# Router lane tiles shared between VectorE and ScalarE, and the store of a visit moved behind the next visit's first activation

## What was changed

ScalarE makes in_row for the twelve odd columns: Square of (lane's place minus column number) into a new tile apart, then Relu of one minus that. VectorE makes the other twelve and all of ids. In layer 1 the store of a visit is issued by ScalarE behind the first h_hi of the next visit; the first two visits are taken out of ScalarE's loop for it, and the last store stands behind the loop. On VectorE the chores move: spare_visits from behind step 5 to behind step 7 of the first visit, late_tokens and destinations from the first visit's last two steps to behind step 7 of the second visit.

```diff
--- before.py
+++ after.py
@@ -51,6 +51,7 @@
 BY_DVE = [t for t in range(NT // B, NT) if t % 2 == 0]
 BY_ACT = [t for t in range(NT) if t not in BY_DVE]
 INV = 4
+BY_SCALAR = list(range(1, 2 * NT, 2))
 OVER = V1 - MUST
 MR = MUST * ST
 SPAN = 2048
@@ -139,7 +140,7 @@
         s_mid, s_mm, dc_mm, att_y = sem("s_mid"), sem("s_mm"), sem("dc_mm"), sem("att_y")
         c_chain, c_done, y_chain, y_read, x_done = sem("c_chain"), sem("c_done"), sem("y_chain"), sem("y_read"), sem("x_done")
         rt_tr, xt_dve, xt_act, rt_logit = (sem(n) for n in ("rt_tr", "xt_dve", "xt_act", "rt_logit"))
-        rt_chain, rt_exp, rt_ln, rt_top, rt_e2 = (sem(n) for n in ("rt_chain", "rt_exp", "rt_ln", "rt_top", "rt_e2"))
+        rt_chain, rt_exp, rt_ln, rt_top, rt_e2, rt_lanes, rt_apart, rt_same = (sem(n) for n in ("rt_chain", "rt_exp", "rt_ln", "rt_top", "rt_e2", "rt_lanes", "rt_apart", "rt_same"))
         rt_assign, rt_rank, rt_dest, rt_place, rt_inv, rt_rows, x_stored = (sem(n) for n in ("rt_assign", "rt_rank", "rt_dest", "rt_place", "rt_inv", "rt_rows", "x_stored"))
         over_chain, over_picked, over_inv, over_rows, tails = (sem(n) for n in ("over_chain", "over_picked", "over_inv", "over_rows", "tails"))
 
@@ -216,6 +217,7 @@
         dl, e2, s2 = (sb(n, [P, NT], F32, rt) for n in ("dl", "e2", "s2"))
         A, pos = (sb(n, [P, E1, NT], F32, rt) for n in ("A", "pos"))
         lo = sb("lo", [P, 2, NT], F32, rt)
+        apart = sb("apart", [P, len(BY_SCALAR), P], F32, rt)
         part = sb("part", [P, MR], F32, rt)
         rt.close()
 
@@ -568,6 +570,18 @@
             act.activation(sc[:, :, :], ez[:, :, :], ACT.Ln, bias=1.0).then_inc(rt_ln, 1)
             act.wait_ge(rt_top, 1)
             act.activation(e2[:, :], dl[:, :], ACT.Exp).then_inc(rt_e2, 1)
+
+            def same_lane(m):
+                act.wait_ge(rt_apart, m + 1)
+                act.activation(in_row[:, BY_SCALAR[m], :], apart[:, m, :], ACT.Relu, scale=-1.0, bias=1.0).then_inc(rt_same, 1)
+
+            act.wait_ge(rt_lanes, 1)
+            for m, n in enumerate(BY_SCALAR):
+                k, t = n // NT, n % NT
+                act.activation(apart[:, m, :], iotaP[:, :], ACT.Square, scale=-1.0, bias=lo[:, k, t:t + 1]).then_inc(rt_apart, 1)
+                if m >= 1:
+                    same_lane(m - 1)
+            same_lane(len(BY_SCALAR) - 1)
             for n in range(2):
                 act.sem_inc(ys_out[n], OUT_CREDIT)
 
@@ -587,9 +601,16 @@
                 act.wait_ge(y_mm[layer], g - 2 + 1 + YMM_CREDIT)
                 act.activation(HH[s % 2][:, :], pH[s % 2][:, :], ACT.Relu).then_inc(hh_done[layer], 1)
 
-            def visit1(v, j, q, another=None):
+            def store_results(v, q):
+                for n in range(2):
+                    act.wait_ge(y_copied[n], 2 * v + 2 + COPY_CREDIT)
+                act.dma_start(ys[bass.ds(v * SLOT, SLOT), :].rearrange("(t p) d -> p t d", p=P), acc[q][:, :, :]).then_inc(ys_out[q], 16)
+
+            def visit1(v, j, q, another=None, owed=True):
                 for s in range(STEPS):
                     hidden(0, step(v, s), s)
+                    if s == 0 and owed:
+                        store_results(v - 1, 1 - q)
                     if s < PIECES:
                         split_hi(0, 1 - q, v + 1, (s,))
                     if s in ROUNDS1 and another is None:
@@ -603,9 +624,6 @@
                 act.wait_ge(ys_out[q], 16 * j + OUT_CREDIT)
                 for tt in range(2):
                     act.activation(acc[q][:, tt, :], pY[tt][:, 0:XD], ACT.Copy).then_inc(y_copied[0], 1)
-                for n in range(2):
-                    act.wait_ge(y_copied[n], 2 * v + 2 + COPY_CREDIT)
-                act.dma_start(ys[bass.ds(v * SLOT, SLOT), :].rearrange("(t p) d -> p t d", p=P), acc[q][:, :, :]).then_inc(ys_out[q], 16)
 
             for half in range(2):
                 c = slice(half * HALF, (half + 1) * HALF)
@@ -616,9 +634,12 @@
                     act.activation(XH[0][r, k, c], src[r, 0:HALF], ACT.Copy).then_inc(xh_done[0], 1)
                     if k == 2:
                         act.activation(XC[0][HB:P, c], src[HB:P, 0:HALF], ACT.Copy).then_inc(xh_done[0], 1)
-            with act.Fori(0, MUST // 2) as j:
+            visit1(0, 0, 0, owed=False)
+            visit1(1, 0, 1)
+            with act.Fori(1, MUST // 2) as j:
                 visit1(2 * j, j, 0)
                 visit1(2 * j + 1, j, 1, j < MUST // 2 - 1)
+            store_results(MUST - 1, 1)
             act.wait_ge(ys_clear, 16 * (V1 - MUST))
             act.wait_ge(rt_tiles, 2)
             used = act.value_load(counts[0:1, 0:1], min_val=MUST, max_val=V1)
@@ -627,7 +648,8 @@
                 with act.Fori(MUST // 2, V1 // 2) as j:
                     with act.If(used > 2 * j):
                         for q in range(2):
-                            visit1(2 * j + q, j, q)
+                            visit1(2 * j + q, j, q, owed=False)
+                            store_results(2 * j + q, q)
             for q in range(2):
                 act.wait_ge(ys_out[q], 8 * used + OUT_CREDIT)
             act.sem_inc(layer1_out, 1)
@@ -806,11 +828,13 @@
             rlink(dve.tensor_reduce(flat24(at), d8[:, :, :, :].rearrange("p k t e -> p (k t) e"), AX.X, ALU.add))
             rlink(dve.tensor_scalar(flat24(hi), flat24(at), -(P - 1) / 2, TO_TILE, ALU.add, ALU.add))
             rlink(dve.tensor_scalar(flat24(hi), flat24(hi), TO_TILE, None, ALU.subtract))
-            rlink(dve.tensor_tensor(flat24(lo), flat24(at), flat24(hi), ALU.subtract))
+            dve.tensor_tensor(flat24(lo), flat24(at), flat24(hi), ALU.subtract).then_inc(rt_lanes, 1)
+            dve.wait_ge(rt_lanes, 1)
             tile_row = row_of[:, :, :].rearrange("p e t -> p (e t)").unsqueeze(1).to_broadcast([P, 2, MR])
             for n in range(2 * NT):
                 k, t = n // NT, n % NT
-                dve.tensor_scalar(in_row[:, n, :], iotaP[:, :], lo[:, k, t:t + 1], None, ALU.is_equal)
+                if n not in BY_SCALAR:
+                    dve.tensor_scalar(in_row[:, n, :], iotaP[:, :], lo[:, k, t:t + 1], None, ALU.is_equal)
                 dve.scalar_tensor_tensor(out=ids[:, n, :, :], in0=tile_row, scalar=hi[:, k, t:t + 1],
                                          in1=token[:, t, :].unsqueeze(2).to_broadcast([P, 2, MR]), op0=ALU.is_equal, op1=ALU.mult).then_inc(rt_place, 1)
             dve.wait_ge(rt_inv, 1)
@@ -843,6 +867,10 @@
                                         moved[:, :].unsqueeze(1).to_broadcast([P, 2 * NT, E1]), ALU.mult))
                 rlink(dve.tensor_reduce(flat24(shift), d8[:, :, :, :].rearrange("p k t e -> p (k t) e"), AX.X, ALU.add))
 
+            def token_places():
+                late_tokens()
+                destinations()
+
             def destinations():
                 rlink(dve.scalar_tensor_tensor(out=flat24(shift), in0=flat24(ixf), scalar=float(SPAN - SLOT), in1=flat24(shift), op0=ALU.mult, op1=ALU.add))
                 rlink(dve.tensor_tensor(flat24(shift), flat24(shift), flat24(late), ALU.mult))
@@ -893,7 +921,7 @@
                 dve.scalar_tensor_tensor(out=HL[s % 2][:, :], in0=pH[s % 2][:, :], scalar=0.0, in1=f32(HH[s % 2][:, :]),
                                          op0=ALU.max, op1=ALU.subtract).then_inc(hl_done[layer], 1)
 
-            def visit1(v, j, q, another=None, opening=False):
+            def visit1(v, j, q, another=None, chores=None):
                 for s in range(STEPS):
                     hidden(0, step(v, s), s)
                     if s < PIECES:
@@ -903,12 +931,8 @@
                     elif s in ROUNDS1:
                         with dve.If(another):
                             prep(0, v + 1, 1 - q, 0, ROUNDS1[s])
-                    if opening and s == STEPS - 3:
-                        spare_visits()
-                    if opening and s == STEPS - 2:
-                        late_tokens()
-                    if opening and s == STEPS - 1:
-                        destinations()
+                    if s == STEPS - 1 and chores is not None:
+                        chores()
 
                 dve.wait_ge(y_mm[0], step(v, STEPS - 1) + 1 + YMM_CREDIT)
                 dve.wait_ge(ys_out[q], 16 * j + OUT_CREDIT)
@@ -939,8 +963,8 @@
                         dve.tensor_tensor(XL[0][:, k, c], src[:, 0:HALF], f32(XH[0][:, k, c]), ALU.subtract).then_inc(xl_done[0], 1)
                     else:
                         dve.tensor_tensor(XC[0][0:K2, c], src[0:K2, 0:HALF], f32(XH[0][0:K2, 2, c]), ALU.subtract).then_inc(xl_done[0], 1)
-            visit1(0, 0, 0, opening=True)
-            visit1(1, 0, 1)
+            visit1(0, 0, 0, chores=spare_visits)
+            visit1(1, 0, 1, chores=token_places)
             with dve.Fori(1, MUST // 2) as j:
                 visit1(2 * j, j, 0)
                 visit1(2 * j + 1, j, 1, j < MUST // 2 - 1)
@@ -1175,6 +1199,7 @@
                     if n >= INV:
                         idle_work(3)
```

(1 more changed line is left out.)

## The program it belongs to

```python
logits = x @ w_gate
noisy_logits = logits + np.log1p(np.exp(x @ w_noise)) * noise
top2 = np.argpartition(-noisy_logits, 2, axis=1)[:, :2]
top2_w = np.exp(top2_l - top2_l.max(-1, keepdims=True))
top2_w /= top2_w.sum(-1, keepdims=True) + 1e-09
for e in range(8):
    for k in range(2):
        mask = top2[:, k] == e
        h = np.maximum(x[mask] @ w1[e], 0.0)
        out[mask] += top2_w[mask, k, None] * (h @ w2[e])
```

## Where the time went without the edit

| what | value |
|---|---|
| median of three runs | 723.97 us (723.22 to 724.62) |
| the profiled execution: its time, and the span of its trace | 724.41 us, 722.7 us |
| TensorE busy | 681.6 us, 94% |
| VectorE, ScalarE, GpSimd busy | 388.6, 279.0, 98.0 us |
| chain that ended last: TensorE, VectorE, ScalarE | 86%, 6%, 2% |
| from the first in_row to the end of the last ids, on VectorE | 108.70 to 117.39 us |
| first gather's issue | 118.50 us |
| ScalarE in 108.0 to 118.6 us | 0.00 us busy |
| stores of the eight visits issued | 154.9 to 341.9 us |
| TensorE's wait for h_lo in the first step of the first visit, with no store ahead of it | 0.20 us |

### Profiler output for the unedited kernel

How to read it: one execution, slowest core, us unless ns; L and a number is a source line. 1 busy time by engine, 2 the same in 40 slices (tenths; PEclk the granted TensorE clock), 3 DMA queues, 4 the chain that set the end, 5 groups by cost and what they waited for, 6 DMA issues and landing times.

```text
span 722.7 us, 11462 instructions
## 1 busy us (share of the span) xinstructions
PE 681.6 (94%) x4258; PEld 623.7 (86%) x4258; DVE 388.6 (54%) x648; ACT 279.0 (39%) x462; POOL 98.0 (14%) x139
## 2 busy tenths in 40 slices
PE   7999988989999999998289999999999999999997
PEld 6888975989999999998288998988898898988896
DVE  5677766665654654653245545555545554454422
ACT  4544620644544544542033423423333332342311
POOL 6343202522021020000602002010200001000000
PEclk8999999999999999999599999999999999999999
DMA  7345661655644648810474425234343243432001
GB/s 223 91 131 147 203 196 37 195 159 151 196 130 120 184 161 283 292 49 10 130 227 140 120 71 159 84 113 134 102 132 88 73 132 97 127 88 73 0 0 36
DMA packets 28665, 91.85 MB, mean 127 GB/s; under 512 B 4656, under 2 KB 10800, under 8 KB 28624
## 3 DMA queue, kind: packets, MB, share of 16 engines
q1 hardware_dynamic: 21328, 75.57, 34.7%
q0 software_dynamic: 3072, 10.49, 5.1%
q10 hardware_dynamic: 4224, 5.24, 2.0%
HBM read 76.87 MB, written 14.42 MB: 126 GB/s over the span
## 4 chain that ended last, share of the span: by engine, by line
PE 86%; DVE 6%; issue 2%; ACT 2%; DMA 1%; POOL 1%; ACTq 1%; DVEq 0%; POOLq 0%
PE pY L1226 13%; PE pY L1228 12%; PE pY L1227 12%; PE pH L1211 9%; PE pH L1212 9%; PE pH L1213 9%; PE pH L1218 4%; PE pH L1216 4%; PE psYa L1099 3%; PE psS L1035 2%; PE pT L1188 1%; PE psYa L1119 1%; DVE h_lo L893 1%; PE psD L1010 1%; PE psL L1142 1%
## 5 line engine op out<-in xcount | busy, mean ns | idle before, releaser
L588 ACT ACTIVATE h_hi<-pH 128x512 fp32r<-128x512 f32 x160 | 95.8, 599 | 282.2 <-PE pH L1218 282.2
L893 DVE SCALAR_TENSOR_TENSOR h_lo<-pH,h_hi 128x512 fp32r<-128x512 f32 x160 | 110.5, 691 | 167.9 <-ACT h_hi L588 167.0
L1226 PE MATMUL pY<-w_hi,h_hi 128*128 128x320 f32 x608 | 189.2, 311 | 7.8 <-DVE h_lo L893 7.5
L1228 PE MATMUL pY<-w_hi,h_lo 128*128 128x320 f32 x608 | 187.5, 308 | 0.0
L1227 PE MATMUL pY<-w_lo,h_hi 128*128 128x320 f32 x608 | 187.5, 308 | 0.0
L1226 PEld LDWEIGHTS pY<-w_hi,h_hi 128*128 128x128 f32 x608 | 114.1, 188 | 16.8 <-issue 9.8
L1211 PE MATMUL pH<-x_hi,w_hi 128*128 128x512 f32 (+3 forms) x324 | 123.8, 382 | 3.0 <-issue 1.6
L698 DVE TENSOR_TENSOR w_lo<-stage,w_hi 128x1024 fp32r<-128x1024 f32 (+1 forms) x80 | 108.6, 1358 | 25.7 <-ACT w_hi L530 25.5
L1212 PE MATMUL pH<-x_lo,w_hi 128*128 128x512 f32 (+3 forms) x324 | 120.9, 373 | 0.0
L1213 PE MATMUL pH<-x_hi,w_lo 128*128 128x512 f32 (+3 forms) x324 | 120.5, 372 | 0.0
L1227 PEld LDWEIGHTS pY<-w_lo,h_hi 128*128 128x128 f32 x608 | 114.1, 188 | 3.3
(11 more groups left out here) (211 smaller groups left out, 643.7 us busy)
## 6 DMA issues: line engine op xcount, KB each, us to landing
stage<-in_w SPq DMA_DIRECT2D x40, 640.0 KB, 3.9
stage<-in_w SPq DMA_DIRECT2D x40, 512.0 KB, 3.5
stage<-in_w SPq DMA_DIRECT2D x40, 256.0 KB, 4.0
results_by_slot<-acc ACTq DMA_DIRECT2D x8, 640.0 KB, 3.4
results_by_slot<-X SPq DMA_DIRECT2D x8, 640.0 KB, 8.3
qk<-in_qk_t SPq DMA_DIRECT2D x16, 240.0 KB
kv<-in_kv_n SPq DMA_DIRECT2D x8, 480.0 KB
og<-in_o_n SPq DMA_DIRECT2D x2, 960.0 KB, 6.9
```

Of the source, the lines that this page charges most:

```text
L588: act.activation(HH[s % 2][:, :], pH[s % 2][:, :], ACT.Relu).then_inc(hh_done[layer], 1)
L893: dve.scalar_tensor_tensor(out=HL[s % 2][:, :], in0=pH[s % 2][:, :], scalar=0.0, in1=f32(HH[s % 2][:, :]), op0=ALU.max, op1=ALU.subtract). ...
L1226: pe.matmul(y[:, 0:XD], hh, wh, start=(f == 0), stop=False)
L1228: return pe.matmul(y[:, 0:XD], hl, wh, start=False, stop=(f == NF - 1))
```

## Forecast, written ahead of the run

TensorE sets the time around the change, waiting for VectorE in the router. Router 1.9, chores 1.6 and borders 1.0 less 0.2 for the last store give 4.3 us off 723.97: 719.7 us, range 717.6 to 721.9 us.

## Timing with the edit

Faster: a run takes 0.93% less time than it did.

The changed kernel took 716.90 us (three runs, 716.76 to 717.91), before 723.97 us: 7.07 us less, ratio 0.9907 with a 95% interval of 0.9884 to 0.9929, so 5.1 to 8.4 us less. The forecast was 719.7 us, with 717.6 us as the lower end of its range: the direction was right, the gain 2.8 us larger than forecast.

The account below looks back on a forecast made before the run.

Parts of the forecast that it names:

- the router: Router: twelve in_rows leave VectorE at 0.17 us each, 2.0 us; VectorE still ends last, so 1.9 us gained.
- the chores: First visit's last step: late_tokens and spare_visits moved behind h_lo end TensorE's 1.73 us idle; about 1.6 us gained.
- the last store: Layer 1's end: the last store comes behind the end of a loop, 0.2 us lost.
- the term for the borders: Between visits: store issued after the next h_hi, so ScalarE's wait for VectorE's copies no longer delays it; 1.0 us gained.
- The halving: Borders: at most 2.0 us, but some late starts are the loop's own, so 1.0 us was taken.
- The bound: Borders: h_lo waits of 3.4 us in seven, about 0.2 us of each staying; at most 2.0 us gained.
- the slack counted: Second visit's end: copies of pY start up to 0.9 us later, but VectorE has over 1.4 us of slack.

## Looking back

### Why the time fell more than predicted

Predicted were 4.3 us: 1.9 us in the router, 1.6 us for the chores, 1.0 us at the borders of visits, less 0.2 us for the last store. Measured were 7.1 us at first (5.1 to 8.4), 5.4 us when the changed kernel was run again (3.9 to 6.9), and 6.4 to 6.5 us when only runs of like mean granted clock are compared (that clock is the share of the full clock that TensorE was granted, averaged over a run; one group has 0.982 or more, the other 0.981 or less). A visit is one expert's eight steps in layer 1, and a border is the stretch between two visits.

**The main cause is the store.** With only the store moved behind the next visit's first h_hi, the kernel took 720.65 us against 723.83 us, 3.2 us less (2.3 to 4.8), and 3.5 to 3.6 us less at equal clock, where 0.8 us was forecast for it (1.0 us less 0.2 us). That is more than the other two parts together: the router's alone gained 1.4 us, the chores' alone 0.9 us. Before, the store stood between ScalarE's copies and its first h_hi of the next visit, and that h_hi leads to VectorE's h_lo and TensorE's next product (h_hi and h_lo are the two parts into which a 128-row piece pH of the hidden layer is split). With the store moved, the stretch from the copies to that product went from 3.56 to 2.95 us at the border behind the sixth visit, with the store part alone as in the changed kernel, and all waits of TensorE for h_lo in layer 1, but for the 1.7 us one in the first visit's last step, went from 3.4 to 0.8 us.

**The step that failed: the term for the borders.** The prediction bounded it at 2.0 us from 3.4 us of waits, less 0.2 us in each of seven; then it halved it to 1.0 us because some late starts were put down to the turn of ScalarE's loop, and took 0.2 us off for the last store. Four things were off.
- The halving had no row behind it. The turn of the loop did not stay in TensorE's way: with the store out of the way h_hi stands ready when pH is, 0.38 us behind pH's last product. The first pair of traces gained 1.93 us behind the first visit's copies, nearly the whole bound, although in it the borders behind the first two visits gained next to nothing (3.21 to 3.18 and 3.59 to 3.58 us).
- The loss at the last store was none: from ScalarE's copies to the store's issue it was 1.12 us before and 0.97 us after.
- The bound was too low. It let 0.2 us stay at every border; with only the store moved that much stayed at three of them, and at three others TensorE no longer waited for h_lo at all. In that trace, with all copies in time as in the first one of before, the stretch from the first visit's copies to layer 2 shrank by 2.4 us (200.66 to 198.26 us), and by 2.6 us when counted from the first gather.
- It also came from a trace with small waits. The unchanged kernel traced again had both engines' copies 0.9 us late behind the third and the fourth visit, and with the store ahead of h_hi TensorE waited 1.29 and 1.76 us where the first trace had 0.36 and 0.81 us. The changed kernel had the same late copies there (1.33 and 1.26 us behind the last product, 0.43 and 0.34 us in the first trace of before), and TensorE waited 0.23 and 0.36 us, because its h_hi no longer stands behind a store that needs VectorE's copies. With late copies on both sides the stretch from the first visit's copies to layer 2 went from 202.29 us (unchanged kernel, second trace) to 198.73 and 198.60 us (changed kernel, two traces), 3.6 to 3.7 us less. The 1.93 us of the first pair set an execution with late copies beside one without.

So the store's place is worth 2.4 to 2.6 us with all copies in time and about 3.6 us with late ones, which fits the 3.2 to 3.6 us of the times. How often copies are late is not known: they were behind both visits in five of eight traces of all kernels, behind one in one, behind none in two.

**The router was right.** Twelve one-hot tiles (in_row) fewer on VectorE at 0.17 us each were to leave 1.9 us; from the start of the subtraction that makes lo, just ahead of these tiles, to the first gather it went from 10.01 to 8.07 us in the changed kernel and to 8.05 us with the router part alone, which took 1.4 us off the time (0.1 to 2.5). ScalarE's pair cost 0.49 to 0.50 us where at most 0.45 us was estimated, still under VectorE's 0.56 us for two columns. In the Trainium skill, "ScalarE: Activation LUTs", What ACT_TABLE_LOAD costs, an activation of N columns takes 186 ns + 0.833 N ns with an immediate scale and bias and about 93 ns more for each pointer operand; for 128 columns that gives an estimate of 0.29 us and 0.39 us. The trace agrees: 0.29 us for the Relu with its immediate bias, 0.39 us for the Square whose bias is a column of lo.

**The chores were right in their place, and wrong about what follows.** The chores are small VectorE operations that stood ahead of the last step's h_lo in the first visit; moved, they were to give 1.6 us, and the prediction said that VectorE has over 1.4 us of slack for the copies that come later by them. The first visit did gain 1.7 us, from the first gather to ScalarE's copies. But the slack counted was VectorE's own: the store waited for these copies, and h_hi for the store. With the chores alone moved, the border behind the second visit grew from 3.59 to 4.41 us and the kernel gained 0.9 us (from 1.7 us gained to 0.3 us lost). With the store moved too, that border took 3.66 us. In the changed kernel the two edits thus help each other. By how much is open: at equal clock the three parts alone sum to 5.0 to 5.4 us, where the changed kernel gained 6.4 to 6.5 us, and the groups are of two to eight runs.

**Part of the first 7.1 us is not the change's.** In the first pair of traces 1.6 us were gained ahead of the router and 0.6 us in layer 2, where nothing was edited. In the attention stage the granted clock from 10 to 18 us was 0.64 in the one and 0.79 in the other, a mixture of the levels 1.2 GHz (0.5) and 2.4 GHz (1.0). The unchanged kernel, traced again, had 1.00 there and 0.86 from 95 to 107 us, and reached the subtraction that makes lo 3.3 us earlier than in its first trace. The Trainium skill says in "TensorE: Matmul & The Clock Gate", Part 1, that the same kernel is granted the full clock sooner or later depending on the gate's phase at its start; by that, these stretches can differ between two executions of one kernel. The trace agrees, with 1.00 beside 0.64 in the same 8 us of the unchanged kernel. Its runs lie at 722.98 us with a mean clock of 0.982 or more and at 725.18 us below, 2.2 us apart without any edit. The first three runs of the changed kernel all had 0.983 to 0.985, while the profiled run of before had 0.978. Of the six later ones two had that much (median 716.45 us) and four had 0.976 to 0.980 (718.79 us), and their median of 718.45 us lies inside the forecast range of 717.6 to 721.9 us. So a part of the miss of the first time is luck in the executions; the miss of the term for the borders is not.

### What to carry to other kernels

A DMA issue on a compute engine's queue that waits for another engine's work ties that engine's next instruction, and all that hangs on it, to the slower of the two; put it behind the first instruction that the critical engine needs. Here that was worth 3.2 us of 724 us. Slack is to be counted up to the last waiter, not to the next instruction of the engine that is delayed. With effects under 1%, list the mean granted clock of every timed run and compare like with like, and trace the unchanged kernel twice before a small wait is taken as its usual size. Then set traces of the same kind beside each other.

### What the runs showed of the hardware that was not expected

Behind the third and fourth visits ScalarE's and VectorE's copies started together 1.2 to 1.4 us behind the start of TensorE's last recorded product in some executions and 0.34 to 0.56 us behind it in others, and the unchanged kernel did both. Of eight traces, five had it behind both visits, one behind the fourth only, two behind neither; two had a mean granted clock of 0.978 and no late copies, but so low a clock stood beside late copies in a third. The records of the products show no gap in front: in the unchanged kernel's second trace 24 products take 3.36 us from 200.22 to 203.58 us at a granted clock of 1.00, while from the last h_hi of that visit to the copies it is 4.54 us, against 3.60 us in its first trace. The other visits never showed it. What delays the copies, and whether the products themselves end late, is open; no kernel was run that separates the two.
